# Linear attention, routed experts and a max-of-three MLP on one core: rows and dots from one product, another order of keys and own sums, the search over three steps, a list from wide comparisons, and weights behind the gathers

**Trace summary.** The page is one execution under the profiler, slowest core; times in us unless marked ns, Lnnn a source line. Parts: engine busy times, 40 slices in busy tenths (PEclk is TensorE's granted clock), DMA queues, the critical chain, the costliest instruction groups (busy, mean ns, idle before and its releaser), DMA issues.

```text
span 739.4 us, 12962 instructions
## 1 busy us (share of the span) xinstructions
PE 706.0 (95%) x4870; PEld 634.1 (86%) x4870; DVE 409.4 (55%) x607; ACT 280.6 (38%) x589; POOL 131.9 (18%) x141
## 2 busy tenths in 40 slices
PE   6899999996799999999999999999999999999995
PEld 6788888885699999999999988888988988889875
DVE  7799999998666666554554545324233243242331
ACT  3355555566366565454354443112022021120110
POOL 5545344530522210000000000010100200201102
PEclk9899999998899999999999999999999999999998
DMA  9967767831575754432433400010000100100001
GB/s 182 206 144 147 148 145 153 205 74 35 151 229 171 214 162 128 138 119 86 128 115 98 128 22 1 1 42 1 21 23 1 43 1 1 43 1 22 23 0 43
DMA packets 148679, 66.44 MB, mean 90 GB/s; under 512 B 119560, under 2 KB 146320, under 8 KB 148624
## 3 DMA queue, kind: packets, MB, share of 16 engines
q1 hardware_dynamic: 131024, 51.13, 27.1%
q0 software_dynamic: 3072, 9.54, 4.1%
q10 hardware_dynamic: 14528, 5.03, 2.6%
HBM read 56.14 MB, written 9.54 MB: 89 GB/s over the span
## 4 chain that ended last, share of the span: by engine, by line
PE 88%; DVE 4%; issue 2%; SPq 2%; DMA 1%; POOL 1%; ACT 0%; DVEq 0%; POOLq 0%
PE bank L1429 13%; PE bank L1431 13%; PE bank L1430 13%; PE score_banks L1429 7%; PE score_banks L1431 7%; PE score_banks L1430 7%; PE turn_banks L1429 3%; PE turn_banks L1431 3%; PE turn_banks L1430 3%; PE bank L1518 3%; PE bank L1552 2%; PE score_banks L1476 2%; PE turn_banks L1463 2%; PE bank L1534 2%; PE bank L1548 2%
## 5 line engine op out<-in xcount | busy, mean ns | idle before, releaser
L672 POOL DMA_INDIRECT out_dram<-o_put,slot_tok x24 | 25.2, 1050 | 438.8 <-DVE o_put L1399 438.8
L1429 PE MATMUL bank<-hh,w2h 128*128 128x432 f32 x192 | 68.9, 359 | 0.0
L1430 PE MATMUL bank<-hl,w2h 128*128 128x432 f32 x192 | 68.7, 358 | 0.0
L1431 PE MATMUL bank<-hh,w2l 128*128 128x432 f32 x192 | 68.7, 358 | 0.0
L1350 DVE SCALAR_TENSOR_TENSOR hl<-score_banks,hh 128x432 fp32r<-128x432 f32 x48 | 29.2, 608 | 65.9 <-ACT hh L883 65.0
L934 ACT CAST gh<-g 128x512 fp32r<-128x512 f32 x36 | 22.4, 621 | 106.7 <-PE bank L1431 60.7
L1429 PE MATMUL score_banks<-xh,w1h 128*128 128x432 f32 x144 | 52.8, 366 | 0.3 <-issue 0.3
L883 ACT ACTIVATE hh<-score_banks 128x432 fp32r<-128x432 f32 x48 | 25.5, 532 | 71.6 <-PE score_banks L1431 71.6
L1430 PE MATMUL score_banks<-xl,w1h 128*128 128x432 f32 x144 | 51.5, 358 | 0.0
L1431 PE MATMUL score_banks<-xh,w1l 128*128 128x432 f32 x144 | 51.5, 358 | 0.0
L1429 PE MATMUL bank<-moh,gh 128*128 128x384 f32 x144 | 48.7, 338 | 0.9 <-DVE gl L1417 0.9
(11 more groups left out here) (230 smaller groups left out, 1758.7 us busy)
## 6 DMA issues: line engine op xcount, KB each, us to landing
w_raw<-in_moe_w_dram SPq DMA_DIRECT2D x77, 384.0 KB
raw_w<-in_w_dram SPq DMA_DIRECT2D x32, 144.0 KB, 3.0
raw_r<-in_r_dram SPq DMA_DIRECT2D x32, 144.0 KB, 3.4
vals<-in_v_dram SPq DMA_DIRECT2D x32, 144.0 KB, 2.7
x_tokens<-x_rows ACTq DMA_DIRECT2D x32, 144.0 KB, 2.8
raw_k<-in_k_dram SPq DMA_DIRECT2D x30, 144.0 KB, 3.5
w_raw<-in_moe_w_out_dram SPq DMA_DIRECT2D x3, 384.0 KB
w_more<-in_moe_w_dram SPq DMA_DIRECT2D x2, 384.0 KB
```

What stands on the lines that cost most here:

```text
L672: pool.indirect_dma_start(out=out, out_offset=bass.IndirectOffsetOnAxis(ap=slot_tok[:, n:n + 1], axis=0), in_=o_put[:, n % SB, :], in_offs ...
L1429: pe.matmul(dst, sh, mh_, start=first, stop=False)
L1430: pe.matmul(dst, sh, ml_, start=False, stop=False)
L1431: return pe.matmul(dst, sl_, mh_, start=False, stop=last)
```

**Starting point.**

| what | value |
|---|---|
| median of 3 runs | 740.86 us (740.39 to 743.51) |
| profiled execution, its own time | 741.24 us |
| its span in the profile | 739.4 us |
| TensorE (PE) busy | 706.0 us, 95% |
| VectorE (DVE) busy | 409.4 us, 55% |
| ScalarE (ACT) busy | 280.6 us, 38% |
| GpSimd (POOL) busy | 131.9 us, 18% |

**Reference program.**

```python
for t in range(S):
    kt, vt, rt, wt = (k[:, :, t], v[:, :, t], r[:, :, t], w[:, :, t])
    cur = np.einsum('bhd,bhe->bhde', u[None] * kt, vt)
    y[:, :, t] = np.einsum('bhd,bhde->bhe', rt, state + cur)
    state = wt[:, :, :, None] * state + np.einsum('bhd,bhe->bhde', kt, vt)
...
logits = xn @ en.T / tau
expert_idx = np.argmax(logits, axis=1)
...
    h = np.maximum(x[mask] @ w1[e], 0.0)
    out[mask] = gate_w[mask, None] * (h @ w2[e])
...
h = np.maximum(np.maximum(x @ w1, x @ w2), x @ w3)
return (h @ w_out).astype(np.float32)
```

**Patch.** Five things are changed. They are independent of each other, except that the second and third share VectorE's order.

1. **Rows and dots from one product.** `emb_cols` becomes `to_rows`, 96 + 8 columns for each half and pair: an identity that leaves out the unused rows of `x_cols` and puts the two heads in order, and the embeddings beside it. `rows_of` issues three products of 104 columns for a half; for the last pair 96 columns. ScalarE writes the identity part once, at the start.
2. **Keys ahead of own sums**: `keys_of(n + 1)` comes before `own_of(n + 1)` on VectorE.
3. **The search over three steps**: `find_experts` does one, two and two instructions after the steps with `n % 4` of 1, 2 and 3.
4. **The list**: the token's number moves to the small operand (`high_tok`), the large one is a plain one-hot (`low_hot`), made by VectorE in three comparisons of six tiles each; ScalarE's six tiles have their two steps interleaved; a cast and `minus_tok` are gone. TensorE takes VectorE's 18 tiles first and ScalarE's six last.
5. **Weights wait for gathers**: SyncE waits for the fourth gathered tile before it loads piece 6 of the first expert and all that follows.

```diff
@@ sync
+            sp.wait_ge(gathered[(reach(0) - 1) % XG], 16)
             for i in range(PEEL):
                 slot(i, i < SWITCH)
@@ scalar, tokens_of
-                src = bank[7] if n + 1 < ALL or h == 0 else bank[3]
-                rows = src[:, 0:HALF * P].rearrange("q (c i d) -> q c i d", c=HALF, i=2)[:, :, ::1 - 2 * h, 0:D]
-                act.copy(x_rows[:, s % XR].rearrange("q c (i d) -> q c i d", i=2), rows).then_inc(rows_out, 1)
                 if n + 1 < ALL:
-                    act.copy(dot_parts[:, first:first + HALF, p, :],
-                             src[:, HALF * P:HALF * (P + E)].rearrange("q (c e) -> q c e", c=HALF)).then_inc(x_ready, 1)
+                    src = bank[7][:, 0:HALF * (PW + E)].rearrange("q (c e) -> q c e", c=HALF)
+                    act.copy(x_rows[:, s % XR], src[:, :, 0:PW]).then_inc(rows_out, 1)
+                    act.copy(dot_parts[:, first:first + HALF, p, :], src[:, :, PW:]).then_inc(x_ready, 1)
+                else:
+                    src = bank[7 if h == 0 else 3][:, 0:HALF * PW].rearrange("q (c e) -> q c e", c=HALF)
+                    act.copy(x_rows[:, s % XR], src).then_inc(rows_out, 1)
@@ scalar, start
+            for x in range(2):
+                for i in range(2):
+                    rows = slice(64 * (i ^ x), 64 * (i ^ x) + D)
+                    act.copy(to_rows[rows, x, :, D * i:D * (i + 1)],
+                             ident[rows, rows].unsqueeze(1).broadcast_to([D, PAIRS, D])).then_inc(emb_ready, 1)
@@ scalar, list
                 act.activation(distance[:, x, :], iota_low[:, :], ACT.Square, bias=low[:, m:m + 1], scale=-1.0
                                ).then_inc(apart, 1)
-            for x in range(BY_ACT):
-                m = NT - BY_ACT + x
-                act.wait_ge(apart, x + 1)
-                act.wait_ge(minus_ok, 1)
-                act.activation(low_tok[:, m, :], distance[:, x, :], ACT.Relu, bias=tok_no[:, m:m + 1],
-                               scale=minus_tok[:, m:m + 1]).then_inc(late_made, 1)
+                if x:
+                    act.wait_ge(apart, x)
+                    act.activation(low_hot[:, m - 1, :], distance[:, x - 1, :], ACT.Relu, bias=1.0, scale=-1.0
+                                   ).then_inc(late_made, 1)
+            act.wait_ge(apart, BY_ACT)
+            act.activation(low_hot[:, NT - 1, :], distance[:, BY_ACT - 1, :], ACT.Relu, bias=1.0, scale=-1.0
+                           ).then_inc(late_made, 1)
@@ vector, find_experts
+                if part == 1:
+                    dve.wait_ge(dots_ok, b + 1)
+                    mark(dve.tensor_reduce(out=best[:, :], in_=dots[:, rows, :], axis=AX, op=ALU.max))
+                elif part == 2:
+                    after(dve.tensor_tensor(maxed[:, :, :], dots[:, rows, :],
+                                            best[:, :].unsqueeze(2).broadcast_to([P, CH, E]), ALU.is_equal))
+                    mark(dve.tensor_tensor(maxed[:, :, :], maxed[:, :, :],
+                                           expert_no[:, :].unsqueeze(1).broadcast_to([P, CH, E]), ALU.mult))
+                else:
+                    after(dve.tensor_reduce(out=lead[:, :], in_=maxed[:, :, :], axis=AX, op=ALU.min))
+                    dve.tensor_tensor(hot[:, :, rows], lead[:, :].unsqueeze(1).broadcast_to([P, E, CH]),
+                                      expert_no[:, :].unsqueeze(2).broadcast_to([P, E, CH]), ALU.is_equal
+                                      ).then_inc(hot_ready, 1)
@@ vector, loop
                 mask(n, 0)
+                if n + 1 < ALL:
+                    keys_of(n + 1)
+                else:
+                    low_chunk(0, 1)
                 if n == 0:
                     own_of(0)
                 elif n + 1 < ALL:
                     own_of(n + 1)
-                if n + 1 < ALL:
-                    keys_of(n + 1)
-                else:
-                    low_chunk(0, 1)
                 mask(n, 1)
...
-                if n > PAIRS and n % PAIRS == 1:
-                    largest_of(n // PAIRS - 1, after)
-                if n > PAIRS and n % PAIRS == 2:
-                    first_of(n // PAIRS - 1, after, hot_ready)
+                if n > PAIRS and n % PAIRS:
+                    find_experts(n // PAIRS - 1, n % PAIRS)
@@ vector, list
-            after(dve.tensor_reduce(out=pos[:, :], in_=placed_at[:, :, :], axis=AX, op=ALU.add))
-            after(dve.tensor_copy(pos_i[:, :], pos[:, :]))
+                after(dve.tensor_reduce(out=pos_i[:, :], in_=placed_at[:, :, :], axis=AX, op=ALU.add))
...
-            dve.tensor_scalar(minus_tok[:, :], tok_no[:, :], -1.0, None, ALU.mult).then_inc(minus_ok, 1)
-            dve.tensor_tensor(high_hot[:, :, :], high[:, :].unsqueeze(2).broadcast_to([P, NT, NT]),
-                              iota_high[:, :].unsqueeze(1).broadcast_to([P, NT, NT]), ALU.is_equal).then_inc(placed, 1)
+            after(dve.tensor_tensor(high_hot[:, :, :], high[:, :].unsqueeze(2).broadcast_to([P, NT, NT]),
+                                    iota_high[:, :].unsqueeze(1).broadcast_to([P, NT, NT]), ALU.is_equal))
+            dve.tensor_tensor(high_tok[:, :, :], high_hot[:, :, :], tok_no[:, :].unsqueeze(2).broadcast_to([P, NT, NT]),
+                              ALU.mult).then_inc(placed, 1)
-            for m in range(NT - BY_ACT):
-                dve.tensor_scalar(low_tok[:, m, :], iota_low[:, :], low[:, m:m + 1], tok_no[:, m:m + 1],
-                                  ALU.is_equal, ALU.mult).then_inc(low_made, 1)
+            for x in range(GROUPS):
+                some = slice(BY_DVE * x, BY_DVE * (x + 1))
+                dve.tensor_tensor(low_hot[:, some, :], low[:, some].unsqueeze(2).broadcast_to([P, BY_DVE, P]),
+                                  iota_low[:, :].unsqueeze(1).broadcast_to([P, BY_DVE, P]), ALU.is_equal
+                                  ).then_inc(low_made, 1)
@@ tensor, rows_of
                 for c in range(HALF):
-                    ins = pe.transpose(dst[:, c * P:(c + 1) * P], x_cols[:, h, c], ident[:, :])
-                if n + 1 < ALL:
-                    for c in range(HALF):
-                        at = HALF * P + c * E
-                        ins = pe.matmul(dst[:, at:at + E], x_cols[:, h, c], emb_cols[:, h, p, :], start=True, stop=True)
+                    if n + 1 < ALL:
+                        ins = pe.matmul(bank[7][:, c * (PW + E):(c + 1) * (PW + E)], x_cols[:, h, c],
+                                        to_rows[:, h, p, :], start=True, stop=True)
+                    else:
+                        ins = pe.matmul(bank[7 if h == 0 else 3][:, c * PW:(c + 1) * PW], x_cols[:, h, c],
+                                        to_rows[:, h, p, 0:PW], start=True, stop=True)
```

More of the change, by code:

```diff
@@ L49, in linear_attention_moe_max_mlp @@
     LIMS = (N + SLOT - 1) // SLOT
-    TOKEN_0 = 1024
-    BY_ACT = 6
-    assert N - TOKEN_0 <= 2048 and TOKEN_0 <= 2048 and P * (NT - BY_ACT) >= TOKEN_0
+    TOKEN_0 = N // 2
+    BY_ACT, GROUPS = 6, 3
+    BY_DVE = (NT - BY_ACT) // GROUPS
+    assert TOKEN_0 <= 2048 and GROUPS * BY_DVE + BY_ACT == NT
     KD = DM // P
@@ L139, in linear_attention_moe_max_mlp @@
     x_rows = sb("x_rows", [P, XR, HALF, PW])
-    emb_cols = sb("emb_cols", [P, 2, PAIRS, E])
+    to_rows = sb("to_rows", [P, 2, PAIRS, PW + E])
     squares = sb("squares", [E, DM])
@@ L166, in linear_attention_moe_max_mlp @@
     tok_no = sb("tok_no", [P, NT])
-    minus_tok = sb("minus_tok", [P, NT])
     distance = sb("distance", [P, BY_ACT, P])
@@ L170, in linear_attention_moe_max_mlp @@
     assert cursor[0] <= raw_end
-    low_tok = sb("low_tok", [P, NT, P], F16)
+    low_hot = sb("low_hot", [P, NT, P], F16)
     high_hot = sb("high_hot", [P, NT, NT], F16)
-    pos, low = sb("pos", [P, NT]), sb("low", [P, NT])
+    high_tok = sb("high_tok", [P, NT, NT], F16)
+    low = sb("low", [P, NT])
     pos_i, high = sb("pos_i", [P, NT], I32), sb("high", [P, NT], I32)
@@ L779, in _ @@
                 rows = slice(64 * i, 64 * i + D)
-                act.copy(emb_cols[rows, :, :, :], bank[7][rows, 0:2 * PAIRS * E].rearrange(
+                act.copy(to_rows[rows, :, :, PW:], bank[7][rows, 0:2 * PAIRS * E].rearrange(
                     "q (x p e) -> q x p e", x=2, p=PAIRS)).then_inc(emb_ready, 1)
@@ L1541, in rows_of @@
                 if s == 0:
[L1542 removed]
+                    pe.wait_ge(emb_ready, 6)
                 pe.wait_ge(cols_taken, s + 1)
@@ L1610, in _ @@
             pe.wait_ge(placed, 1)
-            made = [0, 0]
-            for x in range(NT):
-                by_act = x % (NT // BY_ACT) == NT // BY_ACT - 1
-                made[by_act] += 1
-                m = NT - BY_ACT + made[1] - 1 if by_act else made[0] - 1
-                if by_act:
-                    pe.wait_ge(late_made, made[1])
-                else:
-                    pe.wait_ge(low_made, made[0])
-                ins = pe.matmul(bank[0][:, 0:NT], low_tok[:, m, :], high_hot[:, m, :],
```

(8 more changed lines are left out.)

14 lines of the change are left out of this document (8 added, 6 removed).

**After the run.** The edit saved 1.1% of the run time.

The kernel after the change takes **733.3 us** (median of 4 runs, 732.45 to 734.8) where the kernel before took 741.2 us beside it (4 runs): a ratio of 0.989, 95% interval 0.9861 to 0.992. The forecast was 732.4.

A forecast was written before the change was run, and what follows sets the result against it. Bounds: TensorE and VectorE both nearly full to 175 us, a serial tail, TensorE alone from 199. 3.4 + 1.6 + 0.3 + 1.05 + 2.15 = 8.5 us off 741.24 gives 732.7, less 0.4 for the median: 732.4; 8-in-10 range 729.8 to 736.8.

The forecast's parts named there:

- The product: Attention loop, TensorE: three 104-column products at 0.11 us a pass make a half 0.71 us instead of 0.97, twice a period.
- the second rival: Row products in the loop cost 0.38 to 0.40 us each, each period grows by 0.47: 743.5 us; chance 0.05.
- The period: Attention loop: VectorE becomes the bound, each period falls by 0.26 us, 13 of them give -3.4 us.
- Rival 1: Attention loop's period stays at 9.72 us because something unseen ends in its place: 736.1 us; chance 0.13.
- rival 4: Attention loop's period takes both savings, 13 x 0.24 us more: 729.3 us; chance 0.04.
- the swap by itself I cost at nothing: Attention loop, VectorE: putting keys ahead of own sums was priced at zero by itself.
- The search: VectorE in the loop: three search steps fit the 0.58 us hole before `key_s`, so their present cost goes: -1.6 us.
- The third step of the last batch lands ahead of judge ... nothing.: End of the loop, VectorE: about 0.4 us of search ahead of `judge`, priced at nothing because TensorE is busy then.
- The list: Token list after the loop: three comparisons for 18, 2.6 us for 4.7 on VectorE: -1.05 us, bounds -0.4 and -1.4.
- The gathers: Before the first expert: with weights held back, the fourth tile lands 3.2 us after issue: -2.15 us, bounds 0 and -2.3.
- Rival 3: The fourth gather takes its 5.3 us from the three ahead on GpSimd's queue, not from weights: 734.5 us; chance 0.10.
- The start: Kernel start: delayed first own sums cost 0.45 us, the half-clock first period returns about 0.5; booked together as 0.

The follow-up runs named there:

- e1: Kernel after the change with VectorE's own sums ahead of the keys again: 730.28 us, ratio 0.9846.
- e4: Kernel after the change with the search in two steps (two and three instructions) again, keys first: 733.65 us, ratio 0.9895.
- e12: e9's order, with the last batch's third search step moved behind the judgement and a weight piece's low part moved ahead of the register load: 729.39 us.
- e8: Kernel after the change with the old list (18 narrow comparisons on VectorE), on ScalarE and TensorE too: 734.26 us.
- e3: Kernel after the change without SyncE's wait for the fourth gathered tile: 735.93 us, ratio 0.993.
- e6: Kernel after the change with the last pair's row products moved behind the two counting products on TensorE: 732.35 us.
- e10: The kernel after the change, unedited, in the same rounds on one chip as e9: 732.79 us, ratio 0.9884.
- e9: Kernel after the change in a mixed order, own sums ahead of keys only in steps 0 to 5, 9, 13 and 14: 729.58 us, ratio 0.9835.
- e2: Kernel after the change with rows by turns and narrow products again, the swap kept: 736.74 us, ratio 0.9947.
- e7: Kernel after the change with the last pair's rows made by turns: 731.48 us in one run.

**Why the prediction was right, and where not.**

The forecast of 732.4 lies 0.9 below the median of 733.3. Against the profiled execution (741.24 to 733.99) the saving is 7.25 us where 8.5 were summed. The mechanisms held, save two steps put at nothing that weren't: the swap, and the third search step of the last batch. By its steps:

- **The product.** 0.11 us a pass and 0.71 for the half: a half measured 0.76, with 0.21 saved instead of 0.26. Over a period without the swap the rows give 0.55 us (9.72 to 9.17, e1), the 2 x 0.26 that I had. A product of 104 columns costs about 0.13 us a pass. This is far from the 0.38 to 0.40 a product, to which the second rival came. The Trainium skill (TensorE: Matmul & The Clock Gate, Terms) gives the transpose mode a factor of four for FP32; the traces don't agree: three products of 104 columns were cheaper than three turns with three products of 8, and of the last rows six turns took 0.85 us (176.81 to 177.66 in the kernel before) where six products of 96 columns took 1.55 (172.83 to 174.38 in the kernel after), a factor of 1.8.
- **The period.** 9.46, as worked out, with VectorE as the bound. Rival 1 falls, and so does rival 4 for this kernel. But the step "the swap by itself I cost at nothing" is the one that failed. The same text says that the own sums in front "would have filled a hole", and that with the swap VectorE takes over as bound, so that one of the two savings of 0.26 us is lost: e1 shows what that meant, 9.17 without the swap. With the search in mind a part of it comes back, so that with all edits the swap costs 1.8 us in the loop of the traces (123.17 against 121.41); the medians of e1 and the change lie 3 us apart, of which the start holds a part. The number was right since I had built VectorE's chain with the swap in it; the part that was to blame went without a price.
- **The search.** No bumps in the plain periods, as forecast, though one pause of 0.44 us remains. e4 shows that the hole did it: the third step is worth 0.1 us there. All in all steps 2 to 15 take 123.17 us for 127.42: 4.25 where 3.4 and 1.6 stood. Of the missing 0.75 the pause is 0.2, and 0.4 are in step 14, which turns no w any more: there TensorE's turn of r waits for a mask that stands behind the own sums and the keys (9.45 where it was 9.31, and 0.26 less was summed; 8.88 in e1, with the own sums first). The rest is the 0.2 for a fifth place, which no period of the kernel before shows by itself.
- **"The third step of the last batch lands ahead of judge ... nothing."** This failed: it delays the flag, the register read and the addition of the last dots. By it the addition stands 9.80 us after the scores of step 15 (9.74 before), though the products ahead end 0.30 sooner; without it 9.56 (e4), and 9.45 with a weight piece moved too (e12). I had looked at TensorE's state products beside it and not at what is queued behind it on VectorE itself.
- **The list.** -1.05 forecast; from the counting products' weight load to `slot_tok` 8.81 before, 7.42 after: -1.39, at the far bound. But 0.16 of it is not the edit's: TensorE had the half clock at the counting products before (granted clock 0.50 from 178.8 to 179.4) and the full one after (1.00), and they took 0.32 and 0.36 us there, 0.24 each here. From `cum` on it is 8.19 to 6.96, -1.23, and e8 gives the same, 1.25. The comparison priced at 0.87 was right (2.62 for three); the twelve products took 0.5 and not 0.6, and `high_tok` 0.76 as said.
- **The gathers.** -2.15 forecast, -2.31 measured from `slot_tok` to the first expert product (11.36 to 9.05); e3, the other way, 2.5. Rival 3 falls. That the later weights would make nobody wait holds too: nothing changed after the first expert product.
- **The start.** Forecast 0 net. In the two traces 0.6 us were lost up to step 2, but executions with the same code up to there differ by 3.8 us (37.1 in e6, 40.9 in e4); the mean granted clock of the first 38 us was 0.82 in the trace of the change and 0.91 in e10, which reached step 2 1.4 us sooner. e9 and e10 point to 1 us for the swap; one trace of each is not enough to call it shown.

Added up: start +0.6, loop -4.25, the last pass through it -0.3 as forecast, the flag +0.36 (0.79 less 0.43), list -1.39, gathers -2.31: 7.3 us between the two first expert products (199.04 to 191.72, where 190.5 to 191 had been named). Start, loop and flag fell short by 1.7 us, list and gathers gave 0.5 more than their terms. That these partly cancel is luck, and so are 0.3 us more: the median lies 0.7 below the profiled execution (733.99 to 733.3), where I had taken 0.4. That is how 1.2 us too few became a forecast that is 0.9 off.

**What to carry to other kernels.**

Where two engines are both nearly full, price every reordering for the bound as it will be after the other edits, not as it is: the swap cost nothing with rows by turns (e2) and 0.29 us a period with the new product (e1), and the best order was not one order but a choice per step. Where an idle time has the same length in every trace, to 0.01 us, while the engine named beside it moves, look for what its own engine does that the profile doesn't count. Ahead of a serial tail that waits for a small transfer, it can pay to hold large ones back, even when those are needed soon: here 2.3 us.

**What the runs showed of the hardware.**

- From a cast to the next counted instruction, with a read into a register and a taken branch between them, VectorE stood idle for 1.72 us in all fourteen traces (1.73 in e7). The Trainium skill (Advanced Engine Details and Errata, Control Flow Timing) gives a compare-and-branch 108 ns, so by it most of the time would be left to the read or to fetching the code behind the branch; the Trainium skill (Runtime: NRT & Kernel Launch, Instruction fetch mechanics) says that a taken branch to code outside the engine's current window forces such a fetch. No run here separates the two.
- A gather of one tile took 3.05 us from issue to use with no weight piece issued ahead, 5.35 to 5.54 with two weight pieces of 384 KB issued 0.65 us ahead (e3).
- A float32 pass of 104 moving columns took about 0.13 us, one of 8 columns 0.12, one of 96 columns 0.12 to 0.14: with a full-width weight load ahead of each, the columns were nearly free.
- Executions of kernels with the same code up to step 2 differ there by more than the parts of this change are worth: its scores stood anywhere from 37.1 (e6) to 40.9 us (e4). Stage times inside a trace tell parts of 0.3 us; medians of four runs, which spread over 0.7 to 3 us, don't.
